# Attention and two feed-forward layers on one core: the first batch's value sums, load order and PSUM sets rearranged

**Trace summary.** The page is one execution under the profiler, slowest core; times in us unless marked ns, Lnnn a source line. Parts: engine busy times, 40 slices in busy tenths (PEclk is TensorE's granted clock), DMA queues, the critical chain, the costliest instruction groups (busy, mean ns, idle before and its releaser), DMA issues.

```text
span 1697.1 us, 26543 instructions
## 1 busy us (share of the span) xinstructions
PE 1681.4 (99%) x9293; PEld 1370.2 (81%) x9293; DVE 1156.9 (68%) x1955; ACT 881.5 (52%) x2049; POOL 120.7 (7%) x151
## 2 busy tenths in 40 slices
PE   7999999999999999999999999999999999999999
PEld 6778777777877777788888888888888888888887
DVE  6887666666766666565778666766666766676665
ACT  6776666666666566664666343434343434333333
POOL 4312102020110300000000000000000000000000
PEclk9999999999999999999999999999999999999999
DMA  7633132131313211120233010101010100001000
GB/s 209 162 107 99 35 99 66 46 99 40 105 37 97 66 43 47 32 78 1 99 100 99 1 50 1 50 0 49 0 49 1 37 12 23 27 3 47 0 25 25
DMA packets 91865, 92.00 MB, mean 54 GB/s; under 512 B 9888, under 2 KB 61088, under 8 KB 91808
## 3 DMA queue, kind: packets, MB, share of 16 engines
q1 hardware_dynamic: 85088, 86.01, 16.9%
q10 hardware_dynamic: 6720, 5.24, 1.0%
HBM read 63.96 MB, written 27.26 MB: 54 GB/s over the span
## 4 chain that ended last, share of the span: by engine, by line
PE 96%; DVE 2%; ACT 1%; issue 0%; DMA 0%; SPq 0%; ACTq 0%
PE y_ps L608 46%; PE h_ps L590 45%; PE unit_ps L678 2%; PE unit_ps L636 1%; PE unit_ps L645 1%; DMA temps<-q_t 0%; DVE g_lo L954 0%; DVE temps L967 0%; PE unit_ps L662 0%; DVE w_los L943 0%; DVE temps L964 0%; DVE small L1001 0%; PE h_ps L705 0%; DVE temps L974 0%; PE y_ps L662 0%
## 5 line engine op out<-in xcount | busy, mean ns | idle before, releaser
L590 PE MATMUL h_ps<-x_hi,w_his 128*128 128x512 f32 x1152 | 454.6, 395 | 1.3 <-DVE x_lo L1027 1.0
L590 PE MATMUL h_ps<-x_hi,w_los 128*128 128x512 f32 x1152 | 448.9, 390 | 0.0
L590 PE MATMUL h_ps<-x_lo,w_his 128*128 128x512 f32 x1152 | 448.6, 389 | 0.0
L590 PEld LDWEIGHTS h_ps<-x_hi,w_his 128*128 128x128 f32 x1152 | 216.2, 188 | 50.7 <-issue 6.5
L590 PEld LDWEIGHTS h_ps<-x_hi,w_los 128*128 128x128 f32 x1152 | 216.4, 188 | 46.1
L590 PEld LDWEIGHTS h_ps<-x_lo,w_his 128*128 128x128 f32 x1152 | 216.5, 188 | 43.5
L800 ACT ACTIVATE temps<-temps 128x512 f32<-128x512 f32 x144 | 91.1, 633 | 285.8 <-DVE temps L992 285.8
L964 DVE TENSOR_TENSOR temps<-temps,h_ps 128x512 f32<-128x512 f32 x144 | 98.9, 687 | 202.3 <-ACT temps L786 202.3
L608 PE MATMUL y_ps<-g_hi,w_his 128*128 128x512 f32 x576 | 229.2, 398 | 2.4 <-DVE g_lo L954 2.1
L608 PE MATMUL y_ps<-g_lo,w_his 128*128 128x512 f32 x576 | 225.2, 391 | 0.0
L608 PE MATMUL y_ps<-w_his,g_hi 128*128 128x512 f32 x576 | 224.3, 389 | 0.4 <-DVE g_lo L954 0.4
(11 more groups left out here) (137 smaller groups left out, 2108.4 us busy)
## 6 DMA issues: line engine op xcount, KB each, us to landing
arena<-q_t SPq DMA_DIRECT2D x38, 256.0 KB, 3.9
y_t<-y_stage SPq DMA_DIRECT2D x36, 256.0 KB, 2.2
x_raw<-y_t SPq DMA_DIRECT2D x36, 256.0 KB, 3.9
out<-y_stage SPq DMA_DIRECT2D x36, 256.0 KB, 2.2
x_raw<-x_t SPq DMA_DIRECT2D x32, 256.0 KB, 3.7
arena<-k_t SPq DMA_DIRECT2D x14, 576.0 KB, 4.7
arena<-v SPq DMA_DIRECT2D x28, 256.0 KB, 3.9
arena<-w_in SPq DMA_DIRECT2D x16, 256.0 KB, 2.8
```

The lines of the kernel that those rows point to most:

```text
L590: last = pe.matmul(h_ps[:, c % 2, :], w[:, c, k, :], x[:, k, :], start=(k == 0 and i == 0), stop=(k == KB - 1 and i == 2))
```

**Timings so far.**

- time, median of 3: 1698.85 us (1697.45 to 1698.98)
- the profiled execution: time, span: 1698.88 us, 1697.1 us
- TensorE (PE) busy: 1681.4 us, 99% of the span
- VectorE (DVE) busy: 1156.9 us, 68%
- ScalarE (ACT) busy: 881.5 us, 52%
- GpSimd (POOL) busy: 120.7 us, 7%
- share of the chain that ended last: outputs (L608), hidden products (L590): 46%, 45%

**Computes.**

```python
k_p = k.reshape(B, H, Sp, pool, D).mean(axis=3)      # Sp = 72, pool = 8
v_p = v.reshape(B, H, Sp, pool, D).mean(axis=3)
scores = scale * np.matmul(q, k_p.transpose(0, 1, 3, 2))
attn = softmax(scores)
x = np.matmul(attn, v_p)                             # to (4608 tokens, 512)
h = x @ w_in;   y = (h - np.tanh(h)) @ w_out         # 512 -> 2048 -> 512
h = y @ w_in2;  out = (h * np.cos(h)) @ w_out2
```

**Modification.** In the prelude GpSimd sums the rest rows first and then both halves of the values; VectorE's sum of the first half goes, and it copies the turned probabilities of units 0 and 1 in place of ScalarE. Half of the values and the rest rows are loaded by ScalarE's queue, which issues them when the first keys have landed; on the first queue the fourth queries now stand behind its half of the values. The first four units take other sets (unit 0 the set of h_ps, unit 3 that of unit_ps), and unit 4 takes the first two banks of y_ps, with a fifth row of small. Values of unit 1 come before the turn of unit 3. The counts of dummy transposes change, the split of the first weights moves ahead of the splits of x, and, in every tile, the matmuls of a hidden chunk run kind by kind (high times high first, the low part of x last) with waits to match.

```diff
-        FIRST_SET = [0, 1, 2, 3, 0]
+        FIRST_SET = [3, 1, 2, 0, 4]
-        att_ps = [... for ps in (unit_ps, y_ps, y_ps[:, 2:4, :], h_ps)]
+        att_ps = [... for ps in (unit_ps, y_ps, y_ps[:, 2:4, :], h_ps, y_ps)]
-        BETWEEN = (24, 14, 5)
+        BETWEEN = (22, 10, 10)
-        FIRST_STEPS = 6
+        FIRST_STEPS = 9
+        def first_values(eng, a):
+            for half in range(2):
+                eng.dma_start(v_first[a * MAIN:(a + 1) * MAIN, half * HALF:(half + 1) * HALF, :],
+                              main_rows(0, a, half)).then_inc(first_loaded[PAIRS + half], 16)
...
             load_q(0, 2)                     # SyncE
+            first_values(sp, 0)
             load_q(0, 3)
-            first_values()
-            sp.wait_ge(zeroed, 4)
-            load_rest(0)
...
             def first_spread():              # GpSimd
-                pool.wait_ge(first_loaded[PAIRS + 1], 32)
-                vr = v_first[:, HALF:SIDE, :].rearrange("p i (q d) -> p i q d", q=POOL)
-                tree(0, 0, lambda i, j: vr[:, :, i:j, :],
-                     v_main[:, HALF:SIDE, :].rearrange("p i (o d) -> p i o d", o=1))
                 pool.wait_ge(rest_loaded, 16 * HEADS)
-                rest_tree(0, 3)
+                rest_tree(0, 0)
                 place_rest(0)
+                for half in (1, 0):
+                    pool.wait_ge(first_loaded[PAIRS + half], 32)
+                    vr = v_first[:, half * HALF:(half + 1) * HALF, :].rearrange("p i (q d) -> p i q d", q=POOL)
+                    tree(0, 3 + 3 * (1 - half), lambda i, j: vr[:, :, i:j, :],
+                         v_main[:, half * HALF:(half + 1) * HALF, :].rearrange("p i (o d) -> p i o d", o=1))
...
             def hidden(t, c, layer):         # TensorE
-                for k in range(KB):
-                    if isinstance(t, int) and t == 0 and c == 0:
-                        pe.wait_ge(x_split, KB)
-                    elif c == 0:
-                        pe.wait_ge(x_split, KB * t + k + 1)
-                    for i, (w, x) in enumerate(((w_in_hi, x_hi), (w_in_hi, x_lo), (w_in_lo, x_hi))):
+                for i, (w, x) in enumerate(((w_in_hi, x_hi), (w_in_lo, x_hi), (w_in_hi, x_lo))):
+                    for k in range(KB):
+                        if c == 0 and i != 1:
+                            whole = isinstance(t, int) and t == 0
+                            if whole and i == 0:
+                                pe.wait_ge(x_split, 1)
+                            pe.wait_ge(x_hi_done if i == 0 else x_split, KB * (t + 1) if whole else KB * t + k + 1)
...
             def values(b, u, s=0):
-                pe.wait_ge(turned_copied, UNITS * b + u + 1)
+                if isinstance(b, int) and b == 0 and u < 2:
+                    pe.wait_ge(first_copied, u + 1)
+                else:
+                    pe.wait_ge(turned_copied, UNITS * b + u + 1)
...
-                    pe.wait_ge(first_summed, PAIRS + 1)
+                    pe.wait_ge(pool_step, FIRST_STEPS)
...
-            values(0, 0, 0)
-            turn(3, 3)
-            values(0, 1, 1)
+            values(0, 0, FIRST_SET[0])
+            values(0, 1, FIRST_SET[1])
+            turn(3, FIRST_SET[3])
...
+            act.sem_inc(turned_copied, 2)    # ScalarE
+            act.wait_ge(first_loaded[0], 16)
+            load_rest(act, 0)
+            first_values(act, 1)
-            copy_turned(0, 0)
-            exps(3, 3)
-            copy_turned(1, 1)
-            copy_turned(2, 2)
+            exps(3, FIRST_SET[3])
+            copy_turned(2, FIRST_SET[2])
             first_x_hi(0)
-            copy_turned(3, 3)
             first_x_hi(1)
+            copy_turned(3, FIRST_SET[3])
...
             find_max(3, FIRST_SET[3])        # VectorE
             normalise(1, FIRST_SET[1])
-            dve.wait_ge(first_loaded[PAIRS], 32)
-            dve.tensor_reduce(v_main[:, 0:HALF, :], v_first[:, 0:HALF, :].rearrange("p i (q d) -> p i d q", q=POOL),
-                              AX.X, ALU.add).then_inc(first_summed, 1)
+            first_turned(0)
             normalise(2, FIRST_SET[2])
+            first_turned(1)
             normalise(3, FIRST_SET[3])
-            first_x_lo(0)
             first_w_in_hi()
             w_in_lo_part(0)
+            first_x_lo(0)
```

More of the change, by code:

```diff
@@ L114, in pooled_attention_two_ffn_kernel @@
         table = sb("table", [P, 1])
-        small = sb("small", [P, 4, 5, HEADS])
+        small = sb("small", [P, 5, 5, HEADS])
         arena = sb("arena", [P, 5152])
@@ L125, in pooled_attention_two_ffn_kernel @@
         sets = [arena[:, 2784:5152]] + [t[:, :, :].rearrange("p a b -> p (a b)") for t in (y_stage, x_raw)]
-        sets.append(fourth)
+        sets += [fourth, sets[0]]
         probs = [t[:, 0:NKEY] for t in sets]
@@ L139, in pooled_attention_two_ffn_kernel @@
         unit_ps = ctx.enter_context(nc.psum_tensor("unit_ps", [P, 2, 512], F32))
-        att_ps = [ps[:, 0:2, :].rearrange("p a b -> p (a b)") for ps in (unit_ps, y_ps, y_ps[:, 2:4, :], h_ps)]
+        att_ps = [ps[:, 0:2, :].rearrange("p a b -> p (a b)") for ps in (unit_ps, y_ps, y_ps[:, 2:4, :], h_ps, y_ps)]
         w1_loaded = [sem(f"w1_loaded{i}") for i in range(4)]
@@ L191, in pooled_attention_two_ffn_kernel @@
         turned_copied = sem("turned_copied")
+        first_copied = sem("first_copied")
         pv_done = sem("pv_done")
@@ L311, in main_rows, with load_rest @@
             return key_rows(b, a)[0:MAIN, half * HALF:(half + 1) * HALF, :]
+        def first_values(eng, a):
+            for half in range(2):
+                eng.dma_start(v_first[a * MAIN:(a + 1) * MAIN, half * HALF:(half + 1) * HALF, :],
+                              main_rows(0, a, half)).then_inc(first_loaded[PAIRS + half], 16)
+        def load_rest(eng, b):
+            for a in range(2):
+                for i in range(SIDE):
+                    eng.dma_start(rest_raw[a * MAIN + i * REST:a * MAIN + (i + 1) * REST, :],
+                                  key_rows(b, a)[MAIN:SP, i, :]).then_inc(rest_loaded, 16)
         @block.sync
@@ L351, in load_kv @@
                     return
[L352 to L359, removed]
+                load_rest(sp, b)
             def first_keys(j):
                 sp.dma_start(first_k(j), k_t[0][j * P:(j + 1) * P, :]).then_inc(first_loaded[j], 16)
[L365 to L370, removed]
             def store_x(b, u):
@@ L626, in scores @@
                 elif m == KB:
-                    pe.wait_ge(x_split, 1)
+                    pe.wait_ge(x_split, 2)
                 pe.sem_inc(scores_begun, 1)
@@ L708, in _ @@
             keep_busy(h_ps[:, 0, 0:P], WARM_UP)
[L709 to L714, removed]
+            scores(0, 0, FIRST_SET[0])
+            scores(0, 1, FIRST_SET[1])
+            scores(0, 2, FIRST_SET[2])
+            keep_busy(unit_ps[:, 0, 0:P], BETWEEN[0])
+            scores(0, 3, FIRST_SET[3])
+            turn(0, FIRST_SET[0])
             for u in (1, 2):
                 pe.wait_ge(exp_done, u + 1)
-                keep_busy(att_ps[u][:, 0:P], BETWEEN[u])
-                turn(u, u)
-            values(0, 0, 0)
-            turn(3, 3)
-            values(0, 1, 1)
-            values(0, 2, 2)
-            values(0, 3, 3)
-            scores(0, 4, 0)
+                keep_busy(att_ps[FIRST_SET[u]][:, 0:P], BETWEEN[u])
+                turn(u, FIRST_SET[u])
+            values(0, 0, FIRST_SET[0])
+            values(0, 1, FIRST_SET[1])
+            turn(3, FIRST_SET[3])
+            values(0, 2, FIRST_SET[2])
+            values(0, 3, FIRST_SET[3])
+            scores(0, 4, FIRST_SET[4])
             hidden(0, 0, 0)
             hidden(0, 1, 0)
-            turn(4, 0)
-            values(0, 4, 0)
+            turn(4, FIRST_SET[4])
+            values(0, 4, FIRST_SET[4])
             body(0, 0, 0, attend=True)
@@ L835, in stage_x @@
                 if u == UNITS - 1:
-                    src = of_pairs(0, FRESH[u]).rearrange("p a (j s) -> p a j s", j=HALF)
+                    src = of_pairs(FIRST_SET[u] if isinstance(b, int) and b == 0 else 0, FRESH[u]).rearrange("p a (j s) -> p a j s", j=HALF)
                 else:
@@ L881, in _ @@
             act.activation(table[:, :], ones[:, 0, :], ACT.Exp)
-            exps(0, 0)
-            exps(1, 1)
-            exps(2, 2)
-            copy_turned(0, 0)
-            exps(3, 3)
-            copy_turned(1, 1)
-            copy_turned(2, 2)
+            act.sem_inc(turned_copied, 2)
+            act.wait_ge(first_loaded[0], 16)
+            load_rest(act, 0)
+            first_values(act, 1)
+            exps(0, FIRST_SET[0])
+            exps(1, FIRST_SET[1])
+            exps(2, FIRST_SET[2])
+            exps(3, FIRST_SET[3])
+            copy_turned(2, FIRST_SET[2])
             first_x_hi(0)
-            copy_turned(3, 3)
             first_x_hi(1)
+            copy_turned(3, FIRST_SET[3])
             first_x_hi(2)
             first_x_hi(3)
-            act.sem_inc(y_free, KB)
```

(36 more changed lines are left out.)

**Effect.** About level: a run takes 0.21% more time than it did.

| | before | after |
|---|---|---|
| time, median of 14 runs each | 1699.41 us | 1702.51 us (1700.8 to 1704.46) |
| ratio | | 1.0021, 95% interval 1.0014 to 1.0028 |
| profiled execution: time, span | 1698.88, 1697.1 us | 1702.71, 1701.0 us |
| GpSimd starts on the values | 16.66 us | 19.70 us |
| TensorE's first values | 22.50 us | 26.09 us |

A forecast was written before the change was run, and what follows sets the result against it. TensorE, busy 1393.56 of 1397 us from 300 us on, left only the first 30 us to gain: the last split of x moves from 30.03 to near 27.5, later work shifting as a block, giving 1696.2 us, range 1693.8 to 1699.0.

The forecast's parts named there:

- that the values would land 1 to 1.5 us earlier than before: Prelude loads: 256 KB of queries moved behind the values and half the values on a second queue bring the landing before 16.66.
- one landing for both halves: Prelude, GpSimd: both halves of the values treated as landing together, 16.66 us before any gain from the loads.
- twice 2.61 us for GpSimd's two trees: Prelude: GpSimd adds both halves of the values at 2.61 us each, ending at 21.9 with the landing at 16.66.
- the 2 to 3 us forecast: End of prelude: the last split of x ends near 27.5 us instead of 30.03, 2 to 3 us earlier.
- The clock was put at 1 us either way: TensorE in the prelude, clock 0.92 before: whether new dummy transposes keep it higher is worth perhaps 1 us either way.
- 6.5 to 7 us from TensorE's first values to the last split of x: End of prelude: values start near 20.5 to 21 us and the last split of x ends near 27.5.
- the new order of the hidden products is neutral: Hidden layer from 300 us on: new product order and looser waits cannot gain, TensorE being busy 1393.56 of 1397 us.
- VectorE was about even: Prelude: VectorE loses a 1.87 us reduction on the chain and takes two copies, estimated at 0.7 us each.
- The way to the slower side: Prelude: values' second queue and rest rows delay third and fourth queries; 3 to 4 us gives about 1702.5 us; slower 0.08.

**Why the prediction was wrong.**

**The main cause is the new order and queues of the first loads.** Moved alone into the kernel before, the new load arrangement took 1702.81 us, ratio 1.0019 (1.0010 to 1.0029), as much as the whole change with 1702.51 us, ratio 1.0021 (1.0014 to 1.0028). With the values back on the first queue and the fourth queries back ahead of them, all else as changed, it was 1700.5 us, ratio 1.0007 (0.9999 to 1.0016). It has two parts, the first shown clear of noise, the second not quite. The fourth queries behind the values, alone, gave 1700.87 us, ratio 1.0011 (1.0002 to 1.0021): VectorE finds the maximum of unit 3 ahead of the normalisation of units 1 and 2, so a late fourth load holds all three. Half of the values on a second queue, alone, gave 1700.04 us, ratio 1.0008 (0.9999 to 1.0017). In the changed kernel either can come last: in its profile the values did (19.57 us), with the weights held back both did (20.09 and 19.97). With one of the two put back the time was 1701.21 us (values back on the first queue; in its profile the fourth queries held the chain) or 1701.23 (fourth queries back; in its profile the third queries came late, at 11.27 us instead of 10.33, and held it).

**The step that failed: that the values would land 1 to 1.5 us earlier than before.** It counted 256 KB of queries less ahead of them, and half of them on a second queue. GpSimd began on them at 19.70 us instead of 16.66, so the term was 4 to 4.5 us off and carried the sign with it. The first of the two moves did what was forecast: with the fourth queries behind the values and nothing else changed, GpSimd began at 14.46, 2.2 us earlier. The second did not: with half of the values and the rest rows on the second queue and the fourth queries first it began at 17.30, with both moves at 18.16. A second queue brought no second set of DMA engines. The stretch from 9 to 17 us of the kernel before, and then of the changed one (last three columns: granted clock, busy share of the 16 DMA engines, GB/s):

```profile
9.00:17.00 8.00, 7.44 (x148) 6.65 (x142) 6.22 (x17) 6.86 (x47) 0.34 (x1) 1.00 1.11 232
```

```profile
9.00:17.00 8.00, 6.46 (x133) 5.73 (x133) 5.40 (x15) 7.22 (x49) 2.11 (x4) 1.00 1.13 212
```

The engines were full in both (1.11 and 1.13), and moved no more with two queues. The Trainium skill, "DMA: Bandwidth & Descriptors", section "Issuing engines are not separate DMA queues", says that transfers started by different engines run on the same 16 DMA engines and interleave; the trace agrees. The eight small loads of rest rows (16 KB each) had all been issued by 7.20 us on ScalarE's queue, yet GpSimd got them at 14.13, and the values stood behind them. The second queue of the changed kernel from 7 to 13 us and then from 13 to 19 (packets, MB, share of the 16 engines):

```profile
q10 hardware_dynamic: 128, 0.13, 9.9%
```

```profile
q10 hardware_dynamic: 288, 0.52, 41.5%
```

By 13 us it had moved as many bytes as the rest rows have (eight times 16 KB), and the bytes of its half of the values (twice 256 KB) only after. That fits a delay by the rest rows in front; it is not shown, since the order within the second queue was not tried. That the weights are issued early is not the cause: held back to 13.44 us, they left the values at 20.09.

**What was overlooked: which half lands first.** The prediction reckoned with one landing for both halves. GpSimd takes the second half first, and that one landed last: in the changed kernel the other half was whole at 17.1 us, while GpSimd stood idle from 16.47 to 19.70. Taken in the order of their landing, the two halves would be summed by about 23.3 us instead of 25.84 (an estimate: 17.1 and the 6.14 us that both took). No run tried it.

**A term that was mis-sized: twice 2.61 us for GpSimd's two trees.** Summing the two halves (three additions each) was put at 5.2 us. It took 6.14 in the changed kernel (19.70 to 25.84) and 5.96 with the loads put back. GpSimd and VectorE slow each other there: an addition of GpSimd over 256 columns took 0.72 or 1.05 us, VectorE's pass over 512 columns 0.69 alone and up to 1.63 beside GpSimd. The Trainium skill, "SBUF — State Buffer", section "Who interferes with whom", says that a VectorE instruction with two SBUF inputs contends with a GpSimd instruction that reads SBUF; these durations agree. So even with the values on time at 16.73 us TensorE began on them at 22.95, against 22.50 before: taking the rest rows off the end and putting a second half there was no gain as the change orders it, and the 2 to 3 us forecast did not show. With the halves in the order of their landing it might have been about 1 us (an estimate: begun at 15.3 us, when the rest rows were done and the other half there, 5.96 us would end near 21.3 instead of 22.69); no run shows it.

**The clock was put at 1 us either way.** The forecast left 6.5 to 7 us from TensorE's first values to the last split of x; it was 7.62. TensorE waited 5.68 us before the first values, the granted clock was 0.51 from 22.5 to 28.7 us, and the first two units' values took 1.98 and 1.60 us, the last two 1.03 and 0.98. The kernel before, at 0.72 from 22.5 to 28.7 us, took 7.53 us for the same stretch. So the clock makes no difference between those two that shows, though it may have taken what the forecast hoped to gain there; with the loads put back the stretch was 8.73 us, 1.2 more, at 0.50. In all, the last split of x came at 33.71 us where 27.5 was forecast: 4 to 4.5 us of that are the landing, 0.9 the two sums, and 0.6 to 1.1 this stretch.

**What held.** Nothing changed behind the prelude: in the ten kernels' traces the time from the last split of x to the end was 1666.1 to 1667.3 us, so the new order of the hidden products is neutral, and every microsecond of the prelude goes through to the end. VectorE was about even (two copies of 0.82 us for a reduction of 1.95) and idle before the splits (4.03 us waiting for x_hi). The first two queries were not delayed by the second queue (first scores at 7.99 us, before 8.36). The way to the slower side was named, with the fourth queries in it and 1702.5 us as its price, and got a chance of 8% that no row supported. That 1702.5 us came out to the digit is luck: the third queries, which it counted on, landed as before (10.33 us, before 10.25), and the late values that ended the chain were not in it.

**What stays open.** How the loss divides between the two parts is known to about 1.5 us only, and each kernel has one trace: which load comes last in its other executions is not known. With VectorE summing one half again the second tree was gone from the chain, and the time, 1702.83 us over nine executions from 1698.83 to 1705.81, did not fall: open. What remains with both loads put back, ratio 1.0007 (0.9999 to 1.0016), is not clear of noise.

**What to carry to other kernels.**

With all DMA engines busy, a load moved ahead delayed another: moved ahead of the fourth queries on one queue, the values came 2.2 us earlier and those queries 3.3 us later (15.17 us instead of 11.87). Write down who needs each load, and when, before changing the order, and look for the engine whose program order makes others wait on the one put back. Another issuing queue was no extra bandwidth here (212 GB/s against 232), and what stood first in it were slow small loads. Let an engine take the parts of a load in the order in which they land, and look that up in the trace. When work is moved to an idle engine, size it beside what its neighbour does at that time, not from rows in which it ran alone.

**What the runs showed of the hardware that had not been expected.**

With the queues full, eight loads of 16 KB on their own queue, the last issued by 7.20 us, were not there until 14.13 us. VectorE's pass over 512 columns took 0.69 us alone and 1.59 and 1.54 beside GpSimd's additions. After an idle stretch of 2.37 us TensorE ran at the lower clock (0.50 from 22.5 to 28.7 us) through two units of values and a turn, 1.99, 1.71 and 1.26 us, where the same work took 1.03, 0.87 and 0.70 at full clock (1.00) with all values on the first queue.
